# Routing stage: weight load moved back, group 1 ranked in its own step, five row buffers, ranks by a scan, the fold per expert, a register bound

## What was changed

- The first expert's weights are loaded behind the input of group 6 instead of group 3, and split one piece a step in steps 8 to 15, the low parts on VectorE instead of GpSimd.
- Group 1 is ranked in step 2, its own, as group 0 is in step 1; before, group 1 was ranked in step 3.
- The rows go through a ring of five buffers, the fifth one separate and shared with the line of taps; before, four and two in the weight staging buffer, in a fixed order.
- The picks are stored by expert and tile, a scan on VectorE sums them over the tiles, and two products rank a group instead of nine.
- The fold takes a whole expert at a time, every second step: three products, one read, four transposes.
- The scatter's bound is a register set once, not an immediate.
- The products that only fill TensorE's time (`FILL`) stay.

```diff
-        AT_HOME, RING = 4, 6
-        SLOTS = (0, 1, 2, 3, 0, 1, 4, 5, 2, 3, 0, 1, 4, 5, 2, 3)
+        AT_HOME, RING = 4, 5
+        SLOTS = tuple(i % RING for i in range(NG))
...
-        pick = sb("pick", [P, (TG + 1) * CL], BF16)
+        SUMS = CL * (TG + 1)
+        pick = sb("pick", [P, SUMS + 1], BF16)
+        sums = sb("sums", [P, SUMS], BF16)
+        goes_on = sb("goes_on", [P, SUMS], BF16)
...
+        WEIGHTS_BEHIND, WEIGHTS_IN, AT_ONCE = 6, 8, (1, 2)
...
-            sp.dma_start(w2_turned[half][:, 0, :], src[0, 0:DA, :]).then_inc(turned_loaded[half], 16)
-            sp.dma_start(w2_turned[half][0:DB, 1, :], src[0, DA:D, :]).then_inc(turned_loaded[half], 16)
-
-        def fold(pe, bank, h, e, half, part):
-
-            if part == 0:
-                pe.wait_ge(turned_loaded[half], (e // 2 + 1) * 32 if isinstance(e, int) else (e - half) * 16 + 32)
-            if not (isinstance(h, int) and h == 0):
-                pe.wait_ge(fold_lo_done, h)
-            c = slice(part * F // 2, (part + 1) * F // 2)
-            nc.tensor.matmul(bank[:, :], gates2[:, 0, :], w2_turned[half][:, 0, c], start=True, stop=False)
-            nc.tensor.matmul(bank[:, :], gates2[:, 1, :], w2_turned[half][:, 1, c], start=False, stop=True).then_inc(fold_ready, 1)
-
-        def fold_read(act, bank, h):
-            act.wait_ge(fold_ready, h + 1)
+            sp.dma_start(w2_turned[half][:, 0:2, :], src[0, 0:DA, :].rearrange("p (a c) -> p a c", a=2)).then_inc(turned_loaded[half], 16)
+            for part in range(2):
+                sp.dma_start(w2_turned[half][part * DB:(part + 1) * DB, 2, :], src[0, DA:D, part * F // 2:(part + 1) * F // 2])\
+                  .then_inc(turned_loaded[half], 16)
+
+        def fold(pe, bank, e, half):
+
+            pe.wait_ge(turned_loaded[half], (e // 2 + 1) * 48 if isinstance(e, int) else (e - half) * 24 + 48)
+            if not (isinstance(e, int) and e == 0):
+                pe.wait_ge(fold_lo_done, e * 2)
+            for part in range(3):
+                mm = nc.tensor.matmul(bank[:, :], gates2[:, part, :], w2_turned[half][:, part, :], start=(part == 0), stop=(part == 2))
+            mm.then_inc(fold_ready, 2)
...
-                load_weights(sp, 0)
...
                 for i in range(GB, NG):
                     load(i, i // GB, i % GB)
+                    if i == WEIGHTS_BEHIND:
+                        load_weights(sp, 0)
...
+                last_row = pool.to_reg(CL * CAP - 1)
+
                 def scatter(i, b, k):
 
                     pool.wait_ge(dest_done, i + 1)
@@ -540,12 +548,8 @@
                     for t in range(TG):
                         pool.indirect_dma_start(out=buckets, out_offset=bass.IndirectOffsetOnAxis(ap=idx[:, SLOTS[i], t:t + 1], axis=0),
                                                 in_=rows_of_group(i)[:, t, :], in_offset=None,
-                                                bounds_check=CL * CAP - 1, oob_is_err=False).then_inc(scattered[SLOTS[i]], 16)
-                    if isinstance(i, int) and i < 2:
-                        for q in range(i * N_UP, (i + 1) * N_UP):
-                            pool.wait_ge(w_hi, q + 1)
-                            split_lo(pool, nc.gpsimd, 0, q, w_lo if q < N_UP else w_lo2)
-                    if isinstance(i, int) and i == 1:
+                                                bounds_check=last_row, oob_is_err=False).then_inc(scattered[SLOTS[i]], 16)
+                    if i == 4:
                         pool.wait_ge(fold_lo_done, 2)
                         put_fold(pool, 0, 0)
...
-                    mm = nc.tensor.matmul(p_rank[:, 0:(TG + 1) * CL], before[0:TP, :], pick[0:TP, :], start=True, stop=False)
-                    for s in range(1, TG + 1):
-                        mm = nc.tensor.matmul(p_rank[:, s * CL:(TG + 1) * CL], ones[0:TP, :], pick[0:TP, 0:(TG + 1 - s) * CL],
-                                              start=False, stop=(s == TG))
-                    mm.then_inc(rank_done, 1)
+                    nc.tensor.matmul(p_rank[:, 0:SUMS], before[0:TP, :], pick[0:TP, 1:SUMS + 1], start=True, stop=False)
+                    nc.tensor.matmul(p_rank[:, 0:SUMS], ones[0:TP, :], sums[0:TP, :], start=False, stop=True).then_inc(rank_done, 1)
...
+                def ranked_at_once(i, b, k):
+
+                    conv(i, b, k, 0)
+                    transpose(i - 1, b, k - 1, 0)
+                    transpose(i - 1, b, k - 1, 1)
+                    conv(i, b, k, 1)
+                    conv(i, b, k, 2)
+                    if i == 1:
+                        pe.wait_ge(gates_split, 1)
+                    logits(i - 1, b, k - 1, 0, fill=0)
+                    logits(i - 1, b, k - 1, 1, fill=0)
+                    conv(i, b, k, 3)
+                    if i == 1:
+                        fold(pe, p_fold, 0, 0)
+                        pe.wait_ge(is_mod_done, 2)
+                    ranks(i - 1, b, k - 1)
+                    if i == 1:
+                        fold_turn(pe, p_fold, 0)
...
-                    if not static or i >= 3:
+                    if i > AT_ONCE[-1] + 1:
                         ranks(i - 2, b, (k - 2) % GB)
                     conv(i, b, k, 2)
+                    if k % 2:
+                        fold(pe, p_fold, folds(i, b, k), k // 2)
                     if past:
-                        fold(pe, p_fold, *halves(i, b, k))
                         logits(i - 1, b, (k - 1) % GB, 0)
                     conv(i, b, k, 3)
                     if past:
                         logits(i - 1, b, (k - 1) % GB, 1)
-                        fold_turn(pe, p_fold, i - 1)
+                    if k % 2 == 0 and i > 2:
+                        fold_turn(pe, p_fold, folds(i, b, k) - 1)
...
-                    elif v == 0 and SLOTS[i] >= AT_HOME:
-                        act.wait_ge(w_lo, LO_PIECES)
-                        act.wait_ge(w_lo2, LO2_PIECES)
...
-                    if past:
-                        fold_read(act, p_fold, i - 1)
-                    if i in (2, 3):
-                        act.wait_ge(w_loaded, 16 * W_DMAS)
-                        for q in range((i - 2) * N_UP, (i - 1) * N_UP):
-                            split_hi(act, 0, q)
+                    if k % 2:
+                        fold_read(act, p_fold, folds(i, b, k))
                     read_conv(i, b, k, 3)
                     metas(i, b, k)
-                    if past:
-                        fold_hi(act, p_fold, *folding(i, b, k))
+                    if k % 2 == 0 and i > 2:
+                        fold_hi(act, p_fold, folds(i, b, k) - 1)
+                    if i >= WEIGHTS_IN:
+                        act.wait_ge(w_loaded, 16 * W_DMAS)
+                        split_hi(act, 0, i - WEIGHTS_IN)
...
+                    link(nc.vector.tensor_tensor(pick[0:TP, 0:SUMS].rearrange("p (r j u) -> p u r j", r=2, j=E)[:, 1:TG + 1, :, :], q4(hot),
+                                                 spread(takes), ALU.mult))
                     unlink()
-                    nc.vector.tensor_tensor(pick[0:TP, 0:TG * CL].rearrange("p (t r j) -> p t r j", r=2, j=E), q4(hot), spread(takes),
-                                            ALU.mult).then_inc(pick_done, 1)
+                    nc.vector.tensor_tensor_scan(sums[0:TP, :], goes_on[0:TP, :], pick[0:TP, 0:SUMS], 0.0, ALU.mult, ALU.add).then_inc(pick_done, 1)
...
-                    link(nc.vector.tensor_tensor(q3(place[0:TP, :]), q3(p_rank[0:TP, 0:TG * CL]),
+                    by_tile = lambda a: a.rearrange("p (c u) -> p u c", u=TG + 1)
+                    link(nc.vector.tensor_tensor(q3(place[0:TP, :]), by_tile(p_rank[0:TP, 0:SUMS])[:, 0:TG, :],
                                                  carry[0:TP, :].unsqueeze(1).to_broadcast([TP, TG, CL]), ALU.add))
-                    link(nc.vector.tensor_tensor(place[0:TP, :], place[0:TP, :], pick[0:TP, 0:TG * CL], ALU.mult))
-                    link(nc.vector.tensor_tensor(carry[:, :], carry[:, :], p_rank[:, TG * CL:(TG + 1) * CL], ALU.add))
+                    link(nc.vector.tensor_tensor(q3(place[0:TP, :]), q3(place[0:TP, :]), by_tile(pick[0:TP, 0:SUMS])[:, 1:TG + 1, :], ALU.mult))
+                    link(nc.vector.tensor_tensor(carry[:, :], carry[:, :], by_tile(p_rank[:, 0:SUMS])[:, TG, :], ALU.add))
...
-                        fold_lo(dve, p_fold, *folding(i, b, k))
+                    if k % 2 == 0 and i > 2:
+                        fold_lo(dve, p_fold, folds(i, b, k) - 1)
+                    if i >= WEIGHTS_IN:
+                        q = i - WEIGHTS_IN
+                        dve.wait_ge(w_hi, q + 1)
+                        split_lo(dve, nc.vector, 0, q, w_lo if q < N_UP else w_lo2)
```

More of the change, by code:

```diff
@@ L81, in conv_two_moes @@
         tap_max = sb("tap_max", [1, HEADS])
-        line = sb("line", [1, HEADS, LINE])
+        guest = sb("guest", [P, max(HEADS * LINE, TG * ROW)])
+        line = guest[0:1, 0:HEADS * LINE].rearrange("p (h l) -> p h l", h=HEADS)
```

(91 more changed lines are left out.)

## What the kernel has to compute

```python
# x: 14336 rows of 192; the causal 7-tap convolution first, then two mixtures of 8 experts (F = 1024)
x = einsum('hk,bskhg->bshg', softmax(weight), windows_of(x))

def _moe_ref(x, w_skip, w_gate, w1, w2):        # rows with x @ w_skip > 0 only
    e_idx = argmax(xc @ w_gate, axis=1)
    gate_w = softmax(xc @ w_gate)[e_idx]
    out[do_compute] = xc + gate_w * (relu(xc @ w1[e]) @ w2[e])

def _moe2_ref(x, modality_id, w_gate, modality_bias, w1, w2):
    logits = x @ w_gate + modality_bias[modality_id]
    # argmax and softmax as above, every row: out = gate_w * (relu(x @ w1[e]) @ w2[e])
```

## Baseline

| | |
|---|---|
| time, median of 3 | 1141.01 us |
| profiled execution: own time, span | 1142.82 us, 1141.1 us |
| busy: PE, DVE, ACT, POOL | 1079.4, 667.3, 459.0, 468.9 us |
| fold products L248, first 270 us | 16.3 us in 32 |
| rank products L604, first 270 us | 7.2 us in 128 |
| fold transposes L258, first 270 us | 10.5 us in 64 |
| scatters L541, whole span | 96 of form rows and 32 of form stage, mean 0.95 us |
| first scatter of group 0 | 30.80 us |

### One profiled run, no edit

One profiled execution on the slowest core, in us unless ns is written; L12 is line 12 of the kernel. 1 busy time (PEld: TensorE's weight loads), 2 busy tenths in 40 slices (PEclk: granted clock), 3 DMA queues, 4 the chain that ended last, 5 costly groups with the idle time before them and its releaser, 6 DMA issues.

```text
span 1141.1 us, 26600 instructions
## 1 busy us (share of the span) xinstructions
PE 1079.4 (95%) x8405; PEld 1050.6 (92%) x8406; DVE 667.3 (58%) x1951; ACT 459.0 (40%) x864; POOL 468.9 (41%) x586
## 2 busy tenths in 40 slices
PE   6889995699999999999999999999999999999996
PEld 5778884599999999999989999999999999999995
DVE  4577887477777788688774444444444444444444
ACT  3445442254545355445343333333333333333333
POOL 5577777444243334344343223332332233323324
PEclk9899997799999999999999999999999999999998
DMA  6857753544142432441243111111111111111110
GB/s 161 199 144 187 194 153 116 142 121 130 51 116 60 130 104 60 130 115 53 73 145 110 40 43 43 35 43 43 43 39 39 43 43 35 43 43 42 39 39 23
DMA packets 85369, 97.28 MB, mean 85 GB/s; under 512 B 26706, under 2 KB 76198, under 8 KB 85330
## 3 DMA queue, kind: packets, MB, share of 16 engines
q1 hardware_dynamic: 68714, 67.08, 23.0%
q0 software_dynamic: 15072, 28.47, 7.9%
q10 hardware_dynamic: 1544, 1.26, 0.3%
HBM read 64.59 MB, written 33.96 MB: 86 GB/s over the span
## 4 chain that ended last, share of the span: by engine, by line
PE 83%; DVE 5%; DMA 4%; issue 3%; POOL 2%; ACT 1%; SPq 0%; DVEq 0%; POOLq 0%; ACTq 0%
PE banks L1185 36%; PE banks L1198 23%; PE banks L1194 10%; PE banks L569 2%; DVE valid L1376 2%; POOL buckets L541 1%; DMA stage<-in_w 1%; PE banks L1177 1%; PE banks L1175 1%; PE banks L1174 1%; PE banks L247 1%; PE banks L594 1%; DMA buckets<-rows,idx 1%; PE banks L248 1%; PE banks L593 1%
## 5 line engine op out<-in xcount | busy, mean ns | idle before, releaser
L1185 PE MATMUL banks<-xt,w_up 128*128 128x256 f32 x3600 | 449.8, 283 | 4.4 <-issue 3.0
L1185 PEld LDWEIGHTS banks<-xt,w_up 128*128 128x128 f32 x3600 | 445.9, 190 | 6.1 <-issue 6.1
L1198 PE MATMUL banks<-w_dn,hid_hi 128*128 128x384 f32 (+1 forms) x1440 | 436.8, 366 | 1.7 <-DVE hid_lo L1434 1.7
L1307 ACT ACTIVATE hid_hi<-banks 128x512 fp32r<-128x512 f32 x360 | 214.8, 597 | 495.5 <-PE banks L1185 494.8
L1194 PE MATMUL banks<-w_dn,hid_lo 128*128 128x192 f32 (+1 forms) x1440 | 357.1, 256 | 0.0
L1434 DVE SCALAR_TENSOR_TENSOR hid_lo<-banks,hid_hi 128x512 fp32r<-128x512 f32 x360 | 244.9, 690 | 164.9 <-ACT hid_hi L1307 161.2
L1194 PEld LDWEIGHTS banks<-w_dn,hid_lo 128*128 128x128 f32 x1440 | 274.9, 191 | 0.0
L1198 PEld LDWEIGHTS banks<-w_dn,hid_hi 128*128 128x128 f32 x1440 | 271.4, 188 | 2.1 <-DVE hid_lo L1434 2.1
L389 POOL DMA_INDIRECT out<-y_both,idx x114 | 112.1, 983 | 245.6 <-DVE y_both L1428 210.6
L1105 POOL TENSOR_TENSOR split<-ahead,split 128x256 fp32r<-128x256 f32 x91 | 63.0, 692 | 259.1 <-ACT split L1296 258.9
L1421 DVE TENSOR_SCALAR y_both<-banks,kept 128x192 f32<-128x192 f32 x114 | 42.3, 412 | 179.2 <-PE banks L1198 179.2
(11 more groups left out here) (220 smaller groups left out, 1133.5 us busy)
## 6 DMA issues: line engine op xcount, KB each, us to landing
ahead<-buckets SPq DMA_DIRECT2D x92, 202.0 KB, 2.4
x_in<-in_x SPq DMA_DIRECT2D x16, 672.0 KB
stage<-in_w SPq DMA_DIRECT2D x11, 768.0 KB
kept<-buckets SPq DMA_DIRECT2D x33, 202.0 KB, 2.5
stage<-in_w SPq DMA_DIRECT2D x11, 512.0 KB
stage<-in_w SPq DMA_DIRECT2D x22, 256.0 KB
w_turned<-in_w_t SPq DMA_DIRECT2D x8, 512.0 KB, 6.8
buckets<-empty SPq DMA_DIRECT2D x14, 202.0 KB, 3.5
```

The source lines that it names most:

```text
L1185: mm = nc.tensor.matmul(o, w_up[:, slot, w, f * P:(f + 1) * P], xt[:, a * UNIT:(a + 1) * UNIT], start=(m == 0), stop=(m == len(terms) - 1))
L1198: mm = nc.tensor.matmul(p_y[:, t, 0:2 * COLS], hid_hi[:, f, c], w_dn[:, slot, f, :, 0:COLS], start=(f == 0), stop=(f == FT - 1))
L1307: nc.scalar.activation(hid_hi[:, 2 * b:2 * b + 2, :], p_h[:, b % HB, :].rearrange("p (f c) -> p f c", f=2), ACT.Relu).then_inc(hi_done, 1)
```

## Forecast, written ahead of the run

GpSimd's scatter was taken to bound the routing stage, the first 217 us. With scatters out at 183 to 186 instead of 209, about 24 us less 1 not passed on gave 1141 - 23 = 1118 us, between 1108 and 1128.

## On the chip

Change in run time: +0.91%.

The changed kernel took 1150.36 us, the median of 9 runs (1148.58 to 1158.31), against 1140.9 us of the kernel before in 10 runs (1139.42 to 1145.54): a ratio of 1.0091, with a 95% interval of 1.007 to 1.0113. It is 9.5 us slower. The profiled execution took 1150.82 us with a span of 1149.1 us; the mean granted clock of TensorE fell from 0.978 to 0.963 of full speed.

A forecast was written before the change was run, and what follows sets the result against it.

The forecast's parts named there:

- the pace after the start: Routing steps: 9.3 us a step up to step 7, 10 after; last ranking at 175 us, scatters out at 183 to 186.
- GpSimd bounds the stage before, and the chain from 54.93 to 209.33 us ends in scatters: Routing stage, first 217 us: GpSimd's scatters bound it, not TensorE; 10.0 us a group against about 9.8 a step.
- Group 1 ranked at 41 us, 16 groups without a break, hence 18 us: Start of scatters: group 1 ranked near 41 us instead of 55; 16 groups from 30.8 us end at 191, giving 18 us.
- The register bound shortens the 0.30 us gap: GpSimd's scatters: the bound in a register should shorten the 0.30 us issue gap, so that GpSimd keeps up.
- the forecast 23: Whole kernel: about 24 us off the scatter end at 209, less 1 us perhaps not passed on; 1141 - 23 = 1118.
- TensorE loses 1.2 us a step: TensorE's steps: a quarter of fold passes, most rank products and half of the turns go, about 1.2 us a step.
- A scan of 0.3 us: VectorE's chain in a step: the added scan takes some 0.3 us.
- Steps of 9.3 and then 10 us, the splits the difference: VectorE as limit: 9.3 us a step up to step 7, 10 after; splits add 0.74 us in steps 8 to 15.
- The scatters end one group after the last ranking: End of routing: last ranking at 175 us plus one group of scatters, out at 183 to 186 us.
- The way to a slower kernel: VectorE's steps 8 to 15 grow to 12.5 us, five buffers make ScalarE wait for scatters: 1145 us; slower given 0.03.

## Review

### Why it became slower, and where the prediction failed

The main cause is TensorE's clock. In the changed kernel it stood at 1.2 GHz in four stretches of 7 to 10 us between 72 and 184 us, and its mean there fell from 0.99 to 0.83 of 2.4 GHz. A group of 896 rows then took 11.46 us instead of 10.05, which cost 16.9 us over 12 groups and outweighed the 7.7 us won before them. With fill products (their results are not used) put into TensorE's two waits and nothing else changed, the clock stayed at 1.00, a group took 10.58 us and the kernel 1142.8 us instead of 1150.4. So 10.6 us of the 16.9 went with the clock (7.6 us in the time of the kernel, since the filled kernel reached group 3 2.6 us later). That is rather a lower bound, since the fill takes time too: with the scan kept and the fold put back in halves, also at a clock of 1.00, a group took 10.38 us. The other 4 to 6 us are VectorE's longer chain and the fill's own time, which no run separates. Alone in the kernel before, the chain cost 4 us. The clock is the larger part of the loss and not all of it: the filled kernel is still 2.3 us slower than the kernel before.

The clock fell because two parts of the change met. The ranks by a scan made VectorE's chain 1.00 us a group longer, so TensorE waited 0.71 to 1.34 us before the rank products. The fold of a whole expert in every second step left the steps between without cover for the next wait, 0.17 to 0.77 us before the gate products. With the ranks alone put back the kernel took 1134.0 us, with the fold alone put back 1136.9 us, with both put back 1131.2 us, against 1140.3 us of the kernel before on that chip. From 1131.2 us the scan alone costs 5.7 us and the whole fold alone 2.8 us, but both together 19.2 us: the pair is some 11 us worse than its parts.

In the changed kernel each of the four falls begins at the second wait of such a pair or within 3 us after it; behind the two single waits of that stretch (0.71 and 1.10 us) there is none, and no wait of TensorE there is longer than 1.34 us. The Trainium skill, "TensorE: Matmul & The Clock Gate", section "A second HAM failure mode: psum-queue depth-cycling", tells of another kernel whose TensorE often stands still for a moment between groups of products, and whose clock swings between its two levels. The trace of the changed kernel agrees: 1.34 and 0.77 us of waiting, then a clock of 0.50. In the kernel with the fold put back in halves it does not swing: eleven single waits, most of 0.8 to 1.1 us, one a step, left the clock at 1.00. Nor is the pair of waits a rule: with the first wait of each step filled, one fall was left behind a single wait of 0.77 us. What decides between the two is shown by no run.

The step of the prediction that failed is the pace after the start. It added up VectorE's work to 9.3 us a step, and 10 us with the splits, all at an unchanged clock, and let a lighter TensorE cost nothing. The runs showed 11.46 us. By the two comparisons above, 0.88 to 1.08 us of it is the low clock, and the 0.33 to 0.53 us that are left above 10.05 are VectorE's chain and the fill. The scatters were to be out at 183 to 186 us and were out at 219; an estimate from these paces, 12 groups at 11.46 instead of some 9.85 us, puts 19 us of the miss on this step.

Point by point:

- **GpSimd bounds the stage before, and the chain from 54.93 to 209.33 us ends in scatters.** Half right. GpSimd's pace was 10.05 us a group against 9.8 for TensorE's steps, and 10.09 us with ranks and fold put back. But its lag behind the row numbers grew by only 3 us, from 0.9 to 3.9, over eleven groups, and the profile's chain runs over TensorE's products and VectorE from 71.9 to 186.4 us. So there was next to no slack: with the ranks by a scan put alone into the kernel before, the steps set the pace, at 10.42 us.
- **Group 1 ranked at 41 us, 16 groups without a break, hence 18 us.** The first half held (first scatter at 42.85 us). The second failed: the change ranks groups 0 and 1 at once, while group 2 waits for step 4 and its first scatter comes at 61.40 us after 8.87 us of idle time. The diff showed this, and the sum left it out. The early start is worth 7.7 us at group 3. The sum also left out a wait on this path: before, ScalarE waited 5.6 us, to 71.36 us, for the late scatters of group 1 before it could write their buffer again, and the next convolution followed it; in the changed kernel ScalarE waits for no scatter. How much of the 7.7 us is this wait, no run separates.
- **The register bound shortens the 0.30 us gap.** Wrong: 0.31 us after. It was an expectation with no row behind it, and 5 us of the forecast 23 rested on it.
- **TensorE loses 1.2 us a step.** Right in direction, and booked on the wrong side: freed time in an engine that then waits opened the gaps. No term of the sum held the clock.
- **A scan of 0.3 us.** Mis-sized: 0.465 us, and the pick that feeds it went from 0.292 to 0.724 us and the place product from 0.292 to 0.394 us, because they now run across strides. 1.00 us in place of 0.3. With the old layout alone put back the pick took 0.295 us again.
- **Steps of 9.3 and then 10 us, the splits the difference.** Wrong in size and cause: 11.46 us on average. Between the folds at 65.59 and 89.42 us, before any split, two steps took 23.8 us, as many as with the splits (134.25 to 157.36 us, 23.1). At full clock the splits did not cost anything visible: with ranks and fold put back, and the splits in place, a group took 10.09 us.
- **The scatters end one group after the last ranking.** Short by 4 us. In the changed kernel the last row numbers were ready at 205.1 us and the last scatter ended at 219.2, 14 us later: groups 14 and 15 are ranked only 6.5 us apart, and the scatters of the first hold up those of the second.
- **The way to a slower kernel (VectorE's steps grow, and ScalarE waits for scatters).** Its direction came true (12.5 us a step from step 8 and 1145 us were said, 11.46 us on average and 1150 us measured), but not its means: ScalarE does not wait for scatters in the changed kernel, and the splits cost nothing visible. It should have had more than 0.03.

### What to carry to other kernels

TensorE was busy for 110.5 of 112 us before, without being the slowest engine, and its clock stood at 0.99. A change that lightens such an engine, or makes another engine's answer later, has to be priced with the gaps that it opens, and with the stretch at 1.2 GHz that may stand behind them. Look first at how much slack there is: here the engine that set the pace was slower than the next by only 0.3 us a group. Work lumped into every second step no longer covers a wait in each. When work moves between engines, look at the length of the chain from one to the other, not at the busy time, and cost a rearranged layout by its own strided instructions.

### What was not expected of the hardware

- The same product of 112x128 elements on VectorE, written as bf16, took 292 ns with the output in order and 724 ns with the output strided by nine elements; with the strided one as an input and float32 output in order it took 394 ns, against 292. A sum that reads float32 from PSUM across strides of nine elements took 283 ns, against 282 in order.
- TensorE's clock fell to 1.2 GHz behind waits of 1.34 and 0.77 us, and stayed there through some 10 us of unbroken work; in another kernel 11 waits of up to 2.2 us, 10.1 us in all, spread over as many steps left it at 2.4 GHz from 72 to 184 us, and in a third it fell behind a single wait of 0.77 us.
- An indirect DMA on GpSimd with its bound in a register set once has the same gap of 0.30 us before the next as one with the bound as a number.
